# VectorE's order in a fused attention and two-MLP kernel: one addition moved ahead of the sixth theta pair, one subtraction moved behind the first maximum

### What is the reference?

```python
# attention, 8 heads of 64, a window of 128 keys plus 4 sink keys
scores = scale * q @ k.T ; scores = where(keep, scores, -1e9)
a = exp(scores - max) ; a = a / (sum(a) + 1e-9) ; x = a @ v
# token mixing
theta = x @ w_theta
zr = x * cos(theta) ; zi = x * sin(theta)
y = einsum('ts,bsd->btd', w_tok_r, zr) + einsum('ts,bsd->btd', w_tok_i, zi)
u = x + y
x = u + maximum(u @ w_ch, 0)
# gated MLP
h = maximum(x @ w_in, 0) ; u, v = halves(h)
v_n = (v - mean(v)) / sqrt(var(v) + 1e-6)
v_s = einsum('ts,bsd->btd', w_spatial, v_n) + b_spatial
out = (u * v_s) @ w_out
```

### What was edited?

In VectorE's list, the first tile's maximum stands ahead of `first_low_q(1)`, which makes the rests of the first pair's queries 256 to 767. And `add_y(0)`, the addition of the token product's first block, stands behind `z_product(2)` and ahead of `reduce(5)`, where it stood behind `z_product(3)`. No operation is added or taken away.

```diff
@@ -947,8 +947,8 @@
             first_low_q(0)
             first_low_k()
             limits()
+            maxima(0)
             first_low_q(1)
-            maxima(0)
             maxima(1)
             maxima(2)
             diagonal(1)
@@ -1115,6 +1115,8 @@
                 reduce(k)
                 if k >= HALVES:
                     z_product(k - HALVES + 1)
+                if k == HALVES + 1:
+                    add_y(0)
 
             def input_low(c):
                 dve.wait_ge(s_in_hi, c + 1)
@@ -1122,7 +1124,8 @@
                                   ALU.subtract).then_inc(s_in_lo, 1)
 
             for turn in range(TURNS):
-                add_y(turn)
+                if turn:
+                    add_y(turn)
                 if turn + KC < TURNS:
                     z_product(turn + KC)
                 if turn >= TURNS - KC:
```

### Where does the old version spend its time?

One profiled execution on the slowest core, in us unless ns is written; L12 is line 12 of the kernel. 1 busy time (PEld: TensorE's weight loads), 2 busy tenths in 40 slices (PEclk: granted clock), 3 DMA queues, 4 the chain that ended last, 5 costly groups with the idle time before them and its releaser, 6 DMA issues.

```text
span 421.3 us, 6948 instructions
## 1 busy us (share of the span) xinstructions
PE 405.4 (96%) x2616; PEld 359.4 (85%) x2616; DVE 213.3 (51%) x432; ACT 173.1 (41%) x440; POOL 187.3 (44%) x135
## 2 busy tenths in 40 slices
PE   3999999999999799999999999999999999999996
PEld 2788888877889799999999878878878799999885
DVE  5677777767779953133237474165063113314221
ACT  4677878785685433133230153152232301101220
POOL 3949889992005677776552000000000565343442
PEclk9999999999999999999999999999999999999999
DMA  7568554100001100040000510000011000000222
GB/s 246 219 195 290 184 189 148 45 2 2 6 0 44 58 2 0 16 185 2 0 2 0 213 51 1 2 0 0 0 44 56 2 0 2 0 0 0 100 100 100
DMA packets 9986, 26.35 MB, mean 63 GB/s; under 512 B 1248, under 2 KB 2528, under 8 KB 9952
## 3 DMA queue, kind: packets, MB, share of 16 engines
q1 hardware_dynamic: 8592, 21.71, 14.9%
q0 software_dynamic: 1072, 4.19, 3.0%
q10 hardware_dynamic: 288, 0.00, 0.0%
HBM read 22.76 MB, written 3.15 MB: 61 GB/s over the span
## 4 chain that ended last, share of the span: by engine, by line
PE 88%; DVE 7%; ACT 2%; issue 1%; DMA 1%; SPq 0%; DVEq 0%
PE ps L1166 23%; PE ps L1168 22%; PE ps L1167 22%; PE ps L1221 8%; PE ps L1188 5%; PE ps L1198 4%; PE ps L1236 1%; DVE cos_sb L1055 1%; PE ps L1229 1%; DMA k_raw<-in_k_t 1%; PE ps L1200 1%; DVE sin_sb L916 1%; DVE ps L909 1%; DVE sin_sb L912 1%; DVE x2l L1087 1%
## 5 line engine op out<-in xcount | busy, mean ns | idle before, releaser
L1166 PE MATMUL ps<-tok_hi,zl 128*128 128x384 f32 x192 | 64.3, 335 | 2.4 <-DVE x_t L1061 2.4
L1168 PE MATMUL ps<-tok_hi,zh 128*128 128x384 f32 x192 | 64.1, 334 | 0.0
L1167 PE MATMUL ps<-tok_lo,zh 128*128 128x384 f32 x192 | 64.1, 334 | 0.0
L1061 DVE TENSOR_TENSOR x_t<-ps,x_t 128x768 f32<-128x768 f32 x16 | 15.3, 956 | 55.4 <-PE ps L1168 55.3
L573 ACT ACTIVATE probs<-ps,neg_max 128x132 f32<-128x132 f32 (+1 forms) x96 | 35.6, 386 | 16.3 <-DVE neg_max L884 15.2
L546 POOL DMA_DIRECT2D wo_raw<-in_moe_w_out x1 | 0.8, 788 | 86.1 <-PE ps L1168 86.1
L1166 PEld LDWEIGHTS ps<-tok_hi,zl 128*128 128x128 f32 x192 | 36.0, 188 | 2.7 <-DVE x_t L1061 2.7
L541 POOL TENSOR_TENSOR vl<-vn_sb,vh 128x768 fp32r<-128x768 f32 x8 | 19.6, 2445 | 37.2 <-ACT vh L763 37.2
L1167 PEld LDWEIGHTS ps<-tok_lo,zh 128*128 128x128 f32 x192 | 36.0, 188 | 0.0
L1168 PEld LDWEIGHTS ps<-tok_hi,zh 128*128 128x128 f32 x192 | 36.0, 188 | 0.0
L514 POOL TENSOR_TENSOR zl<-cos_sb,zh 128x768 fp32r<-128x768 f32 x8 | 17.7, 2208 | 38.3 <-ACT zh L714 38.3
(11 more groups left out here) (141 smaller groups left out, 1095.8 us busy)
## 6 DMA issues: line engine op xcount, KB each, us to landing
tok_raw<-in_w_tok SPq DMA_DIRECT2D x6, 768.0 KB, 6.6
v_raw<-in_v_p SPq DMA_DIRECT2D x8, 384.0 KB, 3.0
out<-o_sb SPq DMA_DIRECT2D x12, 256.0 KB, 2.0
k_raw<-in_k_t SPq DMA_DIRECT2D x7, 394.0 KB, 3.8
q_raw<-in_q_t SPq DMA_DIRECT2D x7, 384.0 KB, 3.3
sp_raw<-in_w_sp SPq DMA_DIRECT2D x3, 768.0 KB, 6.4
in_raw<-in_moe_w_in POOLq DMA_DIRECT2D x1, 2048.0 KB, 8.5
th_raw<-in_moe_w_theta SPq DMA_DIRECT2D x1, 1024.0 KB, 8.0
```

Source lines behind the costliest of these rows:

```text
L1166: pe.matmul(dst, w_lo, m_hi, start=first, stop=False)
L1167: pe.matmul(dst, w_hi, m_lo, start=False, stop=False)
L1168: return pe.matmul(dst, w_hi, m_hi, start=False, stop=last)
```

### How fast was the old version?

| | before |
|---|---|
| three runs | 422.68, 423.35, 423.38 us; median 423.35 |
| profiled execution: its own time / span | 423.15 / 421.3 us |
| TensorE (PE) busy | 405.4 us, 96% |
| VectorE (DVE) busy | 213.3 us, 51% |
| ScalarE (ACT) busy | 173.1 us, 41% |
| GpSimd (POOL) busy | 187.3 us, 44% |
| granted TensorE clock | 1.0 of full |
| chain that ended last | PE 88%, DVE 7%, ACT 2%, issue 1%, DMA 1% |

### What happened to the run time?

The kernel now needs 0.69% less time.

| | before | after |
|---|---|---|
| median (lowest to highest), 6 executions each | 423.37 us (422.68 to 425.03) | 420.60 us (420.01 to 421.08) |
| ratio after / before, 95% interval | | 0.9931 (0.9912 to 0.9950) |
| profiled execution: its own time / span | 423.15 / 421.3 us | 420.01 / 418.2 us |
| TensorE busy | 405.4 us, 96% | 404.5 us, 97% |
| VectorE busy | 213.3 us | 214.9 us |

A forecast was written before the change was run, and what follows sets the result against it. The prediction took TensorE to bound the token product, with a single gap of 2.4 us. Its sum was 423.35 - 2.4 + 0.2 (new waits) + 0 (start) = 421.15, say 421.2 us, range 420.4 to 422.4.

The forecast's parts named there:

- the new waits: Token product, fourth block: sixth pair and fourth product move back by up to 0.94 us, partly hidden; estimated cost 0.2 us.
- One reading: Token product: the addition, placed where the third product ended, comes some 6 us before TensorE asks for it.
- The gap, 2.4 us: Token product, third block: TensorE's wait for VectorE's addition that frees its PSUM banks can go whole, winning 2.4 us.
- The start: Kernel start: exponentials and transposes 0.7 us earlier, but queries' rests meet GpSimd's key rests; in sum 0, plus or minus 0.5.
- The strongest way to slower: Start loses about 1.3 us, fourth and fifth blocks wait more than 2.4 us; about 424.5 us, chance of slower 0.03.

### Why was the prediction right, and the term it did not have?

The main cause of the outcome is the one forecast. TensorE sets the time of the token product, and its third block waited 2.4 us for VectorE to add the first block's result, since that addition stood behind the sixth theta pair and one more product in VectorE's list. Ahead of the pair it is done in time, and the wait is gone. From the token stage's first product to the kernel's last one the profiled execution took 282.64 us instead of 285.16, so 2.5 us were won there. The forecast was 421.2 us (420.4 to 422.4); the measured time is 420.6.

Of the 0.6 us between the two, 0.35 is the starting point: the sum began at 423.35, the median of the first three executions, and the kernel before takes 423.0 at full clock. About 0.1 is the new waits, taken for 0.2 us, and the rest is within the scatter of the executions. One reading was too generous: the moved addition was to end some 6 us before TensorE asks for it. Behind the third product it would have ended at about 140.8 us, and TensorE could have begun its third block at about 145.0, so the slack was 4.2 us. In the kernel after it is 4.2 too (140.12 to 144.32). That was enough, and the sum does not use it.

- **The gap, 2.4 us: right, and shown.** With this move alone the kernel took 420.63 us, as much as with the full change. Moved by one place only, the gap was 1.5 us and the time 422.23. The kernel before takes 423.0 us in its executions at full clock, and 423.0 - 2.4 is the 420.6 measured; with the 0.1 us of new wait the agreement is within 0.1.
- **New waits behind it, estimated at 0.2 us: 0.1.** The forecast was that the sixth pair and the fourth product go back by up to 0.94 us, partly hidden. A part was: from the third product to the fourth it was 8.94 us instead of 8.35, 0.6 more, since VectorE's longest wait for GpSimd in this stretch became shorter. GpSimd's rests for the fourth block were ready at 150.51 us, and TensorE's weight load for it began at 150.63, where by the even spacing it would have begun at 150.4. That the rests caused this wait is likely by the times, but the profile names no releaser. There was no slack left: had they come later still, TensorE would probably have paid for it, which no run tried.
- **The start, put at nothing within 0.5 us: right.** With the first maximum moved alone the kernel took 423.84 us, ratio 0.9995 (0.9977 to 1.0013). The forecast had the transposes 0.7 us earlier and the third scores unmoved, as the queries' other rests would stand behind GpSimd's rests of the keys. So it was. Counted from the first scores (6.13 us, before 5.89) the first transposes came 0.7 us earlier, at 8.37 instead of 8.81. The queries' other rests began 0.2 us behind GpSimd's step and took 1.7 us instead of 0.7, and the third scores, at 9.66 instead of 9.58, waited 0.45 us for them: what the transposes had won, this wait took back.
- **The strongest way to slower did not come.** It needed a start that loses a GpSimd step's length and later blocks that wait for more than was won. The start lost nothing that the times show, and the later blocks waited for 0.1 us.
- **What the sum did not have: the clock behind the gap.** The sum took the gap at its length. In 17 of 40 executions of the kernel before, the mean granted clock was 0.995 or 0.996 instead of 1.0, and their median is 1.4 to 1.6 us longer than that of the others. Where this happens is read from the profile of the kernel with the first maximum moved alone, which has the same gap and fell in this group: the clock was at half for 3.4 us, from 0.4 us ahead of the gap's end on, and 1.4 us was lost behind the gap. None of the 12 executions of the two kernels that have the addition ahead of the pair showed it, and none of the 12 in which the gap was filled with spare products. The median of the kernel before moves with the share of such executions: it was 423.4 us beside the full change, 424.2 and 423.3 in the two later sets. So the gain by medians came out between 2.8 and 3.5 us, where the gap alone explains 2.4 or 2.5. The forecast started from three executions (423.35) and the profile of one at full clock, in which nothing of this can be seen. That the result still lies in the range owes something to luck: from the 424.2 us of the later set the same sum would have given a range that begins at 421.2, above the 420.6 measured.

The Trainium skill, "TensorE: Matmul & The Clock Gate", section "Part 1: The HAM clock gate (the "warmup" mystery)", says that the clock of TensorE is either 1.2 or 2.4 GHz, by how busy it has been, and that what watches this runs free of the kernel, so that the same kernel differs from run to run. This case's runs agree: 0.50 and 1.00 are the levels, and a gap of 2.4 us was followed by the lower one in 17 of 40 executions, one of 4.5 us in 4 of 4, one of 1.5 us in none of 10. That the phase of what watches is what tells the 17 from the 23 was not tried.

The Trainium skill, "SBUF — State Buffer", section "SBUF: two separate sides", says that VectorE and GpSimd share a pair of ports, and that a VectorE operation with two SBUF inputs, or in a two-port mode, and one of GpSimd keep each other out for their whole length; with two SBUF inputs only where the GpSimd operation reads SBUF. The traces agree: the queries' rests, with two SBUF inputs, took 1.69 us beside GpSimd's rests of the keys and 0.69 ahead of them. The additions, with one input in PSUM, took 0.94 to 0.96 us wherever they stood, also the one from 148.57 us in the kernel before, which lay inside a GpSimd subtraction (148.41 to 150.37).

### What carries over to other kernels?

Where one engine sets the time of a stage and its list has a single wait there, look in the releasing engine's list for what stands ahead of the releasing operation without being needed as early, and then check the slack of what is moved back. Price an idle gap of TensorE by its length and by the clock behind it. Here the clock fell behind a gap of 2.4 us in 17 of 40 executions, behind one of 4.5 us in 4 of 4, behind one of 1.5 us in none of 10. Look at the clocks and the spread of the times for a second group: a profile at full clock won't show it. Before moving a small VectorE step, look whether GpSimd works on SBUF at its new place.

### What did the runs show of the hardware?

- With a gap of 2.4 us in TensorE's work, 17 of 40 executions of the same kernel had a mean granted clock of 0.995 or 0.996, and so had 7 of 12 of a kernel with the same gap. In the one of these 7 that was profiled, the clock went to half while TensorE was still idle and was back 3.0 us after work had begun (products 0.32 us apart until 149.8, 0.17 from 150.1). With 2.24 us of spare products in the gap it happened in none of 12, though 0.3 us of idle time were left.
- Behind a gap of 4.5 us, in all 4 executions, the mean clock was below 1.0. In the profiled one it was still full when work began at 149.89 us, and fell 0.8 us later, for 3.4 us. A stretch at half clock can so lie behind products at full speed, and need not begin where the idle time ends.
- A longer wait of VectorE for GpSimd at one place was given back at another: 2.39 us instead of 0.75 for one pair of operations, 0.92 instead of 2.85 for another, in the same stage, so that one addition more on VectorE's list (0.94 us) made that stretch of the list 0.6 us longer.
